# Low parts of operands in two operations each on GpSimd, and one pair of weight low parts moved behind two of them

## The diff under test

`operand_lo` takes a range of the two 128-row blocks of an operand. GpSimd's `part_lo` calls it twice, once for each block, with the semaphore raised by the second; VectorE's `part_lo` still makes both in one. And in GpSimd's list `split_wd_lo(0)`, two operations, goes from ahead of `split_w_lo(1)` to behind `part_lo(1, "A12")`.

```diff
-        def operand_lo(engine, k, name):
+        def operand_lo(engine, k, name, kt=slice(0, 2)):
             j = k % 2
-            return engine.tensor_tensor(x_lo[j][:, XS[name], :, :], operand(k, name),
-                                        x_hi[j][:, XS[name], :, :].bitcast(F32), ALU.subtract)
+            return engine.tensor_tensor(x_lo[j][:, XS[name], kt, :], operand(k, name)[:, kt, :],
+                                        x_hi[j][:, XS[name], kt, :].bitcast(F32), ALU.subtract)
...
             def part_lo(k, name):
                 pool.wait_ge(x_hi_ready[name], k + 1)
-                operand_lo(nc.gpsimd, k, name).then_inc(x_ready[name], 1)
+                operand_lo(nc.gpsimd, k, name, slice(0, 1))
+                operand_lo(nc.gpsimd, k, name, slice(1, 2)).then_inc(x_ready[name], 1)
...
-            split_wd_lo(0)
             split_w_lo(1)
             part_lo(1, "A11")
             part_lo(1, "A12")
+            split_wd_lo(0)
             sum_3(1)
             part_lo(1, "A22")
```

## The computation

```python
# attention: state = gamma * state + k_t v_t^T ; y_t = scale * q_t @ state
def _moe_ref(x, w_gate, w_val, w_out, rms_g):
    rms = np.sqrt(np.mean(x * x, axis=-1, keepdims=True) + 1e-06)
    xn = x / rms * rms_g
    g = xn @ w_gate                      # (1536, 512) @ (512, 1536)
    silu = g * (1.0 / (1.0 + np.exp(-g)))
    val = xn @ w_val
    return (silu * val @ w_out).astype(np.float32)

def _moe2_ref(x, domain_probs, w1, w2):  # 4 experts, 512 -> 1024 -> 512
    p = domain_probs / (domain_probs.sum(-1, keepdims=True) + 1e-09)
    for e in range(E):
        h = np.maximum(x @ w1[e], 0.0)
        out += p[:, e:e + 1] * (h @ w2[e])
    return out
```

## Where the time went without the edit

| what | before |
|---|---|
| time, median of 3 runs | 853.41 us (852.61 to 854.93) |
| the profiled execution's own time | 852.45 us |
| its span | 850.7 us |
| PE (TensorE) busy | 834.2 us, 98% |
| DVE (VectorE) busy | 477.0 us, 56% |
| POOL (GpSimd) busy | 403.0 us, 47% |
| ACT (ScalarE) busy | 236.4 us, 28% |
| granted TensorE clock, mean | 0.997 |

### Profiler output for the unedited kernel

One profiled execution on the slowest core, in us unless ns is written; L12 is line 12 of the kernel. 1 busy time (PEld: TensorE's weight loads), 2 busy tenths in 40 slices (PEclk: granted clock), 3 DMA queues, 4 the chain that ended last, 5 costly groups with the idle time before them and its releaser, 6 DMA issues.

```text
span 850.7 us, 12760 instructions
## 1 busy us (share of the span) xinstructions
PE 834.2 (98%) x4840; PEld 772.4 (91%) x4840; DVE 477.0 (56%) x777; ACT 236.4 (28%) x463; POOL 403.0 (47%) x440
## 2 busy tenths in 40 slices
PE   9997999999999999999999999999999999999998
PEld 8777999999999998888989989899899889898897
DVE  4598544555555458775554554554554545545545
ACT  1565322222233225322221222222222222212221
POOL 3797753637271838733836236336336326325100
PEclk9999999999999999999999999999999999999999
DMA  9821010001010010100201101101100100110003
GB/s 349 294 107 50 25 51 26 25 32 44 25 50 26 25 50 25 50 1 21 78 2 49 50 1 50 50 1 50 50 13 37 50 34 18 50 50 1 26 11 137
DMA packets 13451, 44.45 MB, mean 52 GB/s; under 512 B 1488, under 2 KB 1616, under 8 KB 13392
## 3 DMA queue, kind: packets, MB, share of 16 engines
q1 hardware_dynamic: 13104, 43.00, 14.2%
q10 hardware_dynamic: 288, 0.64, 0.2%
HBM read 40.49 MB, written 3.15 MB: 51 GB/s over the span
## 4 chain that ended last, share of the span: by engine, by line
PE 59%; DVE 1%; issue 0%; ACT 0%; DVEq 0%
PE bank L508 20%; PE bank L507 20%; PE bank L506 19%; DVE x_sum L230 0%; DVE x_lo L234 0%; DVE h_lo L952 0%; ACT x_hi L687 0%; DVE x_all L978 0%; DVE out_acc L993 0%; DVE out_acc L989 0%; DVE c L919 0%; DVE bank L912 0%; ACT u L692 0%; DVEq L977 0%; DVEq L911 0%
## 5 line engine op out<-in xcount | busy, mean ns | idle before, releaser
L506 PE MATMUL bank<-x_hi,w_hi 128*128 128x384 f32 x784 | 264.3, 337 | 9.0 <-DVE x_lo L234 4.8
L508 PE MATMUL bank<-x_lo,w_hi 128*128 128x384 f32 x784 | 263.6, 336 | 0.0
L507 PE MATMUL bank<-x_hi,w_lo 128*128 128x384 f32 x784 | 263.5, 336 | 0.0
L993 DVE SCALAR_TENSOR_TENSOR out_acc<-bank,p_norm,out_acc 128x512 f32<-128x512 f32 x180 | 134.9, 749 | 127.7 <-PE bank L508 127.7
L506 PEld LDWEIGHTS bank<-x_hi,w_hi 128*128 128x128 f32 x784 | 147.8, 188 | 17.1 <-issue 9.6
L507 PEld LDWEIGHTS bank<-x_hi,w_lo 128*128 128x128 f32 x784 | 147.6, 188 | 5.4
L508 PE MATMUL bank<-wd_lo,h_hi 128*128 128x512 f32 x384 | 151.6, 395 | 0.0
L507 PE MATMUL bank<-wd_hi,h_lo 128*128 128x512 f32 x384 | 151.2, 394 | 0.0
L506 PE MATMUL bank<-wd_hi,h_hi 128*128 128x512 f32 x384 | 149.5, 389 | 1.0 <-DVE out_acc L989 1.0
L508 PEld LDWEIGHTS bank<-x_lo,w_hi 128*128 128x128 f32 x784 | 147.6, 188 | 0.0
L336 POOL TENSOR_TENSOR w_lo<-w_raw,w_hi 128x256 fp32r<-128x256 f32 x196 | 141.3, 758 | 3.1 <-ACT w_hi L659 0.9
(11 more groups left out here) (69 smaller groups left out, 868.9 us busy)
## 6 DMA issues: line engine op xcount, KB each, us to landing
w_raw<-wu SPq DMA_DIRECT2D x28, 512.0 KB, 4.4
ring<-qkv SPq DMA_DIRECT2D x23, 512.0 KB, 7.6
wd_raw<-wd SPq DMA_DIRECT2D x22, 512.0 KB, 3.5
out<-out_acc SPq DMA_DIRECT2D x12, 256.0 KB, 2.0
y_decay<-t_y_decay SPq DMA_DIRECT2D x6, 256.0 KB, 4.9
ring<-qkv ACTq DMA_DIRECT2D x1, 512.0 KB, 7.6
small_sb<-small ACTq DMA_DIRECT2D x1, 114.0 KB, 5.1
```

Source lines behind the costliest of these rows:

```text
L506: pe.matmul(dst, s_hi, m_hi, start=first, stop=False, skip_group_check=True)
L507: pe.matmul(dst, s_lo, m_hi, start=False, stop=False, skip_group_check=True)
L508: return pe.matmul(dst, s_hi, m_lo, start=False, stop=last, skip_group_check=True)
L993: nc.vector.scalar_tensor_tensor(out=to, in0=new, scalar=p, in1=to, op0=ALU.mult, op1=ALU.add).then_inc(posted, 1)
```

## A guess before measuring

TensorE, busy 98% of the span, was taken as the bound; waits of 0.9 + 0.8 + 0.55 = 2.25 us plus 0.85 us of clock gave about 3.1 us, so 850.3 us, range 848.3 to 853.0.

## Measured

Change in run time: -0.64%.

| | before | after |
|---|---|---|
| time, median | 853.41 us (852.23 to 854.93, 5 runs) | 847.90 us (846.87 to 849.61, 5 runs) |
| the profiled execution's own time | 852.45 us | 846.87 us |
| its span | 850.7 us | 845.1 us |
| PE busy | 834.2 us | 832.3 us |
| DVE busy | 477.0 us | 471.5 us |

The ratio is 0.9936, with a 95% interval of 0.9917 to 0.9955: 5.5 us faster, 0.4 us beyond the low end of the range that was given. Beside the experiments, on another occasion, the same kernel came out at 0.9947 (0.9931 to 0.9964), 4.5 us by that ratio, which would lie inside the given range; the two intervals overlap.

What follows compares the result with a forecast made beforehand.

Steps and rivals of the forecast that it cites:

- VectorE's low parts near 75 to 81 us: First layer: with GpSimd's halves VectorE's x_lo ends some 0.9 us sooner; 0.9 us counted once, for TensorE's wait at 81.18.
- the wait at 65 us: First layer: moving wd_lo frees VectorE's x_lo and the normalising ahead of ScalarE's copy; 0.55 us off TensorE's wait at 65.00.
- the step that failed first: Second layer's start: x_lo at 358.58 took 2.13 us beside GpSimd's; 0.8 us of TensorE's 1.7 us wait counted as gained.
- the term that was under-weighted: Clock 0.55 for 3.8 us behind the waits; dip probably shrinks or goes, 1.7 us at stake, half weight adds 0.85 us.

Runs made afterwards that it cites:

- the second cluster of waits filled: Kernel before, with 14 extra matmuls of no use in TensorE's two waits near 77 and 80 us; 852.62 us, ratio 0.9990.

## Review

### Why the prediction was right in its mechanism and too small in its sizes

The main cause of the 5.5 us: GpSimd's shorter operations, and one pair that was moved out of the way, let VectorE in sooner, so that VectorE's low parts, for which TensorE waits, come sooner. Near 75 us the same subtraction on VectorE took 2.57 us before the change and 1.77 us after it. Where GpSimd's operation was kept out of VectorE's way altogether, it took 0.95 us. This gave 2.2 us of TensorE's waits at the start of the second layer and, with the move, 1.5 us in the first; a spell at half clock, which was gone, gave the rest.

The Trainium skill says as much on the page "SBUF — State Buffer", section "Who interferes with whom": a VectorE instruction with two SBUF inputs and a GpSimd instruction that reads SBUF shut each other out for the whole instruction. This case's traces agree: 2.57 us beside a whole operation, 1.77 us beside a halved one, 0.95 us beside none, and VectorE's 128x384 operations with a PSUM operand stayed at 0.55 to 0.57 us beside GpSimd's.

**The first layer's waits: right.** The prediction counted 0.9 us for VectorE's low parts near 75 to 81 us and 0.55 us for the wait at 65 us, 1.45 us. The traces show 0.9 and 0.7 us, and 1.5 us in all with the small waits between. It held that the wait put down to GpSimd's weight low parts is really ended by ScalarE's copy behind the normalising; moving that copy ahead alone cut the wait from 1.18 to 0.63 us. The move alone, with all low parts whole, brought 1.8 us by the ratio (851.61 us), of which its trace has 0.9 us in the waits of this stretch.

**The second layer: the step that failed first.** The prediction read "I count 0.8 us of TensorE's 1.7 us wait" beside a low part of VectorE at 358.58 us. That wait ends at 340.89 us, 18 us earlier; it had been taken from the view of waits, which gives the releaser's name and line and not the time. Behind 358.58 us lies another wait, of 1.0 us. In this stretch TensorE had five waits, 4.09 us in all, and all five hung on VectorE's list, while the prediction priced one. With the halves VectorE's first low part there took 1.53 us instead of 2.35 us, which brought the rest of the list forward, by 0.8 us at the first of these waits and 1.0 us at the second. 1.89 us remained, 0.61 us of it a new wait for GpSimd's own low part. With the halves taken back for the second layer only, the waits came back in full (4.1 us) and the kernel took 849.73 us, against 847.90 and 848.81 us of the whole change on two occasions. The term was 0.8 us and measured 2.2 us.

**The clock: the term that was under-weighted.** "At half weight it adds 0.85 us". At stake, by the prediction's own working, were 1.7 us; two profiled executions of the changed kernel, one with the dip and one without, differ by 1.6 us there. In the pair that gave the 5.6 us the whole dip went. Over the runs it is a matter of frequency. Of the 56 runs of the kernel before that were made beside the experiments, 54 had a mean clock below 1.000, and the mean shortfall was 0.0028; of 11 runs of the kernel after, 4 were below, with a mean shortfall of 0.0007. Times the span, that is 2.4 us less 0.6 us, 1.8 us, as an estimate from clocks that are given to three decimals. That TensorE's idleness brings it on was shown by filling its waits with matmuls of no use: 8 of 12 runs then had 1.000. Their median time fell by 0.8 us only, where the mean clocks would give 2.4 us; 0.5 us went outside the span and 1 us isn't explained. So 1.8 us is what the clocks say, and the times don't confirm it.

With 1.45 + 2.2 + 1.7 us the sum would have been 5.35 us, or 848.1 us.

**What the prediction didn't see: the halves without the move.** By the medians the halves alone brought 2.9 us (850.71 us) and the move alone 2.0 us (851.61 us), 4.9 us together; the whole change brought 5.5 us on one occasion and 4.4 us on another, so that the times don't show that the two need each other. A trace does show what the move can guard against. With the halves but no move, GpSimd's weight low part of the down layer was issued at 57.32 us, at the same time as VectorE's low part of S2, and held it for 1 us; TensorE waited 2.08 us there instead of 0.74 us. In the kernel before VectorE's was issued 1.5 us ahead of GpSimd's. Whether this happens in every run isn't shown; one execution was profiled.

### What to carry to other kernels

Where two engines shut each other out, cut the operations of the one that nobody waits for, and cut them only so far that their own end doesn't become the next wait: halves gained (847.90 us), quarters gave a good part of the gain back (850.45 us), and halving the engine that is waited for made the kernel slower than it had been (857.22 us). Before pricing a wait, look up its time in the timeline, since the name of its releaser may belong to another operation of the same line, and price every wait that hangs on the same list. And a stretch with many short waits can cost its clock as well, in some runs and not in others, so price it over several runs' clocks.

### What the runs showed of the hardware that was not expected

- A GpSimd subtraction of 128x768 takes 1.85 us, of 128x384 1.01 us, of 128x192 0.60 us (medians of the groups). Cutting one in two costs about 0.2 us, in four 0.6 us, beside the turns that the other engine takes in between: 4.20 us instead of 2.34 us for one operand.
- The half clock moves: it stood at 81 to 85 us in the kernel before, at 68 to 71 us with the halves alone, at 65 to 69 us with the second cluster of waits filled, and nowhere in 7 of 11 runs after the change (mean clock 1.000). TensorE had each time been idle for some microseconds in all just before it, in pieces of 0.7 to 2.1 us. Two executions of the kernel after with nearly the same waits had it once, at 80 to 84 us, and once not; it cost 1.6 us.
- Idle time that was taken out of one wait by an earlier copy on ScalarE (0.55 us) came back 13 us later in another place (0.53 us), since VectorE then met GpSimd's operation at a worse moment.
